# Attention: two heads tile by tile in turn, short key tiles side by side, the product with V in two parts

## The diff under test

Two neighbouring heads are now worked on in turn, tile by tile (tile j of head 2p, then tile j of head 2p + 1). Four heads of q, k and V are held instead of three and two. The weights of the two tiles lie side by side in one buffer of 1152 columns, so that the short key blocks of both, 64 columns each, are transposed together as one block of 128; V is laid out to match. The two column halves of TensorE hold the two heads' products, which are turned back by two short transpositions instead of a product with the folding matrix. The product with V of a pair of tiles runs in two parts: half its key blocks after the even iteration's transposition, the rest in the odd iteration before it. The gate's partial products run in odd iterations. Router steps come at other tiles, and GpSimd loads heads in pairs.

```diff
--- before.py
+++ after.py
@@ -59,7 +59,9 @@
     NG = TT // GT
     GW = GT * P
     UNITS = 2 * FC
-    HEADS_IN = 3
+    HEADS_IN = 4
+    PT = 2 * NT
+    PAIRS = NHEAD // 2
     PRE = NB * 2
     assert PRE == NCH
 
...
         k_lo = sb("k_lo", [P, HEADS_IN, S], F32R, a)
-        v_sb = sb("v_sb", [P, 2, KB + 1, DH], F32, a)
-        pt = sb("pt", [P, 2, KB, P], F32, a)
-        ot = sb("ot", [P, NT + 2, P], F32, a)
-        fold = sb("fold", [P, DH], F32, a)
+        v_sb = sb("v_sb", [P, HEADS_IN, KB + 1, DH], F32, a)
+        pt = sb("pt", [P, 3, KB, P], F32, a)
+        ot = sb("ot", [P, NT + 1, P], F32, a)
         gate_t = sb("gate_t", [P, NT, P], F32, a)
...
@@ -214,26 +215,41 @@
             return ps[:, 2 * i, 510:512]
 
         T_BANK, O_BANK = 6, 7
+        LAST_BANK = [0, 1, 2, 3, T_BANK]
         SUM_AT = P + 2 * NE
 
-        def tail_of(t):
-            return NT + t % 2
-
-        def sums_of(t):
-            return t % NT
-
-        def back_at(t):
-            h, m = divmod(t - 3, NT)
-            return (h - 1, range(2 * m, min(2 * m + 2, NT))) if m < 3 else None
-
-
-        X_AT = 7
-        PART_AT = X_AT + 2
+        def head_of(at):
+            pair, i = divmod(at, PT)
+            return 2 * pair + i % 2
+
+        def rows_at(at):
+            return at % PT // 2
+
+        def weights_of(at):
+            return p_sb[:, at // 2 % 2, at % 2 * S:(at % 2 + 1) * S]
+
+        def evicted(at):
+            return 3 * (at // 2) + at % 2
+
+        def sums_of(u):
+            return u % NT
+
+        def back_at(at):
+            pair, i = divmod(at - PT - 2, PT)
+            if pair < 0:
+                return None
+            if pair % (H // 2) >= H // 4:
+                return pair * NT + i if i < NT else None
+            return pair * NT + i // 2 if i % 2 == 0 else None
+
+
+        X_AT = 8
+        PART_AT = X_AT + 3
         GATE_AT = PART_AT + 4
         G_DONE = GATE_AT + 2 * (NT - 1)
         RANK_AT = G_DONE + 12
-        assert G_DONE == 4 * NT + 1
-        ROUTE_AT = G_DONE - 1
+        EXP_AT, GAP_AT = 24, 30
...
-                n = b * H + h
+            def load_pair(p):
+                if 2 * p >= HEADS_IN:
+
+                    pool.wait_ge(sm["qk_done"], CREDIT + PT * (p - 1))
+                for n in (2 * p, 2 * p + 1):
+                    s = n % HEADS_IN
+                    pool.dma_start(q_pair[:, s, 0:S], q2[n:n + 1, :, :]).then_inc(hi_loaded[s], 16)
+                    pool.dma_start(k_hi[:, s, :], k2[n:n + 1, :, :]).then_inc(hi_loaded[s], 16)
+                pool.dma_start(w_hi[:, p * CH:(p + 1) * CH], chunks[p:p + 1, :, :]).then_inc(w_hi_ld[0], 16)
+
+            def split_head(n):
...
-                    split_head(b, h, route)
-                if route and not more:
-                    pool.wait_ge(sm["idx_ready"], CREDIT + b)
-                    carry_wait(pool, b - 1)
-                    scatter(x_rows[(b - 1) % 2], 0, 2 * NT)
-
-            split_head(0, 0)
-            split_heads(0, False, True)
-            for b in range(1, NB - 1):
-                split_heads(b, True, True)
-            split_heads(NB - 1, True, False)
+                    split_chunk(lo, lo % 2, slice(lo * CH, (lo + 1) * CH))
+                split_head(2 * p + 1)
+                if b > 1 and g == 0:
...
                 def evict(t):
-                    j = t % NT
-                    r = rows_of(j)
-
-                    act.wait_ge(sm["pt_done"], CREDIT + b * TILES + t + 1)
-                    if t > 1 or route:
-                        act.wait_ge(sm["pv_done"], CREDIT + b * TILES + t - 1)
+                    at = b * TILES + t
+                    r = rows_of(rows_at(at))
+
+                    act.wait_ge(sm["pt_done"], CREDIT + at + 1)
+                    if at > 2:
+                        act.wait_ge(sm["pv_done"], CREDIT + (at - 3) // 2 + 1)
                     if route and PART_AT <= t <= PART_AT + 2 * (NT - 1) and (t - PART_AT) % 2 == 0:
                         act.wait_ge(sm["part_done"], CREDIT + (b - 1) * NT + (t - PART_AT) // 2 + 1)
                         copy(gate_t[:, (t - PART_AT) // 2, :], ps[:, O_BANK, 2 * P:3 * P], "gate_ev")
-                    if t > 1 or route:
-                        both = slice(sums_of(t - 2), tail_of(t) + 1, tail_of(t) - sums_of(t - 2))
+                    if at > 2 and at % 2 == 1:
+                        u = (at - 3) // 2
+                        both = slice(sums_of(u), NT + 1, NT - sums_of(u))
                         copy(ot[:, both, :], ps[:, O_BANK, 0:2 * P].rearrange("p (a r) -> p a r", a=2), "ev_done")
-                    else:
-                        copy(ot[:, tail_of(t), :], ps[:, O_BANK, P:2 * P], "ev_done")
-                    copy(pt[:, t % 2, :, 0:r], ps[:, T_BANK, :].rearrange("p (k r) -> p k r", k=KB)[:, :, 0:r], "ev_done")
+                    elif at % 2 == 1:
+                        copy(ot[:, NT, :], ps[:, O_BANK, P:2 * P], "ev_done")
+                    copy(pt[:, at % 3, :, 0:r], ps[:, T_BANK, :].rearrange("p (k r) -> p k r", k=KB)[:, :, 0:r], "ev_done")
 
                 if not route:
                     exp(0)
...
             def bc(x):
                 return x.unsqueeze(2).to_broadcast([P, NT, NE])
...
@@ -814,34 +821,37 @@
                 def mask(t):
 
                     dve.wait_ge(sm["exp_done"], CREDIT + b * TILES + t + 1)
-                    dve.wait_ge(sm["pt_done"], CREDIT + b * TILES + max(t - 1, 0))
+                    at = b * TILES + t
+                    dve.wait_ge(sm["pt_done"], CREDIT + max(at - 2 - at % 2, 0))
                     nc.vector.scalar_tensor_tensor(
-                        out=p_sb[:, t % 2, 0:S].rearrange("p (a n) -> p a n", a=2), in0=score(b * TILES + t),
+                        out=weights_of(at).rearrange("p (a n) -> p a n", a=2), in0=score(b * TILES + t),
                         scalar=stat[:, slot(b * TILES + t), 1:2], in1=e_sb[:, t % 2, :].rearrange("p (a n) -> p a n", a=2),
                         op0=ALU.is_ge, op1=ALU.mult,
-                        accum_out=row_sum[:, (t // NT) % 2, t % NT:t % NT + 1]).then_inc(sm["mask_done"], 1)
-
-                def invert(h):
-
-                    dve.wait_ge(sm["mask_done"], CREDIT + b * TILES + NT * (h + 1))
-                    if b * H + h > 1:
-
-                        dve.wait_ge(sm["o_done"], CREDIT + 3 * (b * H + h - 1))
-                    link(nc.vector.tensor_scalar(row_den[:, :], row_sum[:, h % 2, :], 1e-9, None, ALU.add))
-                    nc.vector.reciprocal(row_rcp[:, h % 2, :], row_den[:, :]).then_inc(sm["inverted"], 1)
-
...
+                def invert(pair, place):
+                    heads = slice(2 * pair % HEADS_IN, 2 * pair % HEADS_IN + 2)
+                    den = place.rearrange("p (a j) -> p a j", a=2)
...
+
+                        dve.wait_ge(sm["o_done"], CREDIT + NT * (pair - 1))
+                    link(nc.vector.tensor_scalar(den, row_sum[:, heads, :], 1e-9, None, ALU.add))
+                    nc.vector.reciprocal(row_rcp[:, heads, :], den).then_inc(sm["inverted"], 1)
+
+                def normalize(u, sums):
+                    pair, j = divmod(u, NT)
+                    of, g = divmod(pair, H // 2)
+                    r, n = rows_of(j), 2 * pair % HEADS_IN
+                    dve.wait_ge(sm["inverted"], CREDIT + pair + 1)
+                    if g == 0 and of > 1:
+
+                        dve.wait_ge(sm["scattered"], 16 * 2 * NT * (of - 1))
+                    quarters = x_rows[of % 2][0:r, j, :].rearrange("p (a c k i) -> p a c k i", a=2, c=DH // Q, k=KC)
                     nc.vector.tensor_tensor(
-                        quarters[:, :, c:c + DH // Q, (h % H) * DH // P, :],
-                        sums[0:r, 0:hi - lo, :].rearrange("p j (c i) -> p j c i", i=Q),
-                        row_rcp[0:r, h % 2, lo:hi].unsqueeze(2).unsqueeze(3).to_broadcast([r, hi - lo, DH // Q, Q]),
+                        quarters[:, :, :, g, :], sums[0:r, :, :].rearrange("p a (c i) -> p a c i", i=Q),
+                        row_rcp[0:r, n:n + 2, j:j + 1].unsqueeze(3).to_broadcast([r, 2, DH // Q, Q]),
                         ALU.mult).then_inc(sm["o_done"], 1)
 
...
-                def back(place, h, j):
-                    r = rows_of(j)
-                    return pe.matmul(place[0:r, :], ot[:, j, 0:r], fold[:, :], start=True, stop=True)
+                def back(places, u):
+                    r = rows_of(u % NT)
+                    for a in range(2):
+                        part = slice(a * DH, (a + 1) * DH)
+                        tr = pe.transpose(places[a][0:r, :], ot[part, sums_of(u), 0:r], ident[part, part])
+                    return tr
 
                 def scores(t):
-                    h, j = divmod(t, NT)
-                    s = (b * H + h) % HEADS_IN
+                    at = b * TILES + t
+                    n, j = head_of(at), rows_at(at)
+                    s = n % HEADS_IN
                     if j == 0:
 
```

(162 more changed lines are left out.)

74 lines of the change are left out of this document (32 added, 42 removed).

## The program it belongs to

```python
scale = 1.0 / np.sqrt(q.shape[-1])
scores = scale * np.matmul(q, k.transpose(0, 1, 3, 2))
thresh = np.max(scores, axis=-1, keepdims=True) - tau
scores = np.where(scores >= thresh, scores, -1000000000.0)
scores = scores - np.max(scores, axis=-1, keepdims=True)
attn = np.exp(scores)
attn = attn / (np.sum(attn, axis=-1, keepdims=True) + 1e-09)
return np.matmul(attn, v).astype(np.float32)
...
logits = x @ w_gate
noise_scale = np.log1p(np.exp(x @ w_noise))
noisy_logits = logits + noise_scale * noise
top2 = np.argpartition(-noisy_logits, 2, axis=1)[:, :2]
```

## The kernel as it stood

| | |
|---|---|
| time, median of 3 (lowest to highest) | 1374.82 us (1374.74 to 1375.32) |
| time of the profiled execution; its span | 1373.73 us; 1372.2 us |
| granted TensorE clock, mean | 0.986 |
| busy: TensorE, VectorE, ScalarE, GpSimd | 95%, 68%, 35%, 30% |
| first matmul of the scores starts | 12.46 us |
| split of k into its low part (L410), mean of one | 1.41 us |
| split of a weight chunk (L381), mean of one | 2.41 us |
| load of k_raw, issue to landing | 3.4 us |

### Its profile

The page is one execution under the profiler, slowest core; times in us unless marked ns, Lnnn a source line. Parts: engine busy times, 40 slices in busy tenths (PEclk is TensorE's granted clock), DMA queues, the critical chain, the costliest instruction groups (busy, mean ns, idle before and its releaser), DMA issues.

```text
span 1372.2 us, 25482 instructions
## 1 busy us (share of the span) xinstructions
PE 1303.7 (95%) x7906; PEld 1091.9 (80%) x7907; DVE 937.0 (68%) x2211; ACT 486.7 (35%) x952; POOL 416.6 (30%) x367
## 2 busy tenths in 40 slices
PE   6999999999964999999999999998799999999999
PEld 5888888888852887877877878876689898989897
DVE  6887897887954898898888988953434343434333
ACT  4667667667640221121111212211122222222222
POOL 5443454464322505234153351503610101010000
PEclk9999999999997999999999999999899999999999
DMA  5544456464325545647656475415401010101000
GB/s 171 164 127 138 131 157 183 122 204 154 91 70 182 172 159 177 199 152 246 198 170 205 161 238 191 168 39 182 132 14 56 16 52 15 54 17 52 18 6 23
DMA packets 86384, 171.72 MB, mean 125 GB/s; under 512 B 11184, under 2 KB 38064, under 8 KB 86320
## 3 DMA queue, kind: packets, MB, share of 16 engines
q0 software_dynamic: 25776, 79.70, 18.2%
q1 hardware_dynamic: 28432, 67.31, 15.2%
q10 hardware_dynamic: 32112, 23.87, 5.9%
HBM read 143.28 MB, written 27.53 MB: 124 GB/s over the span
## 4 chain that ended last, share of the span: by engine, by line
PE 76%; DVE 9%; DMA 7%; issue 3%; POOL 2%; ACT 1%; ACTq 1%; DVEq 0%; POOLq 0%; SPq 0%
PE ps L1120 6%; PE ps L1135 5%; PE ps L1283 5%; PE ps L1265 5%; PE ps L1281 5%; PE ps L1266 5%; PE ps L1282 5%; PE ps L1267 5%; DMA xb<-x_routed 4%; PE ps L1220 4%; PE ps L1207 4%; PE ps L1209 4%; PE ps L1222 4%; PE ps L1221 4%; PE ps L1208 4%; DVE ps L947 3%
## 5 line engine op out<-in xcount | busy, mean ns | idle before, releaser
L947 DVE STREAM_TRANSPOSE ps<-ps 32x256 f32<-32x256 f32 x656 | 304.9, 465 | 13.1 <-PE ps L1209 3.0
L381 POOL TENSOR_TENSOR w_lo<-w_raw,w_hi 128x1024 fp32r<-128x1024 f32 x80 | 192.0, 2406 | 189.5 <-DMA w_hi<-chunks 123.0
L799 DVE TENSOR_REDUCE row_max<-ps 128x1 f32<-128x576 f32 x160 | 120.8, 755 | 54.1 <-PE ps L1112 51.8
L1220 PE MATMUL ps<-w_hi,ht_hi 128*128 x344 | 137.2, 399 | 6.1 <-DVE ht_lo L956 6.1
L1014 DVE TENSOR_SCALAR g_raw<-ex 128x384 f32<-128x384 f32 x96 | 36.4, 379 | 151.8 <-ACT ex L651 151.8
L1207 PE MATMUL ps<-w_hi,xb_hi 128*128 x344 | 136.7, 397 | 3.5 <-DVE xb_lo L940 3.5
L525 ACT ACTIVATE e_sb<-ps,stat,exp_scale 128x576 f32<-128x576 f32 x160 | 134.1, 838 | 14.9 <-DVE stat L810 14.8
L1209 PE MATMUL ps<-w_hi,xb_lo 128*128 x344 | 136.5, 397 | 0.0
L1222 PE MATMUL ps<-w_hi,ht_lo 128*128 x344 | 136.5, 397 | 0.0
L1221 PE MATMUL ps<-w_lo,ht_hi 128*128 x344 | 135.3, 393 | 0.0
L1208 PE MATMUL ps<-w_lo,xb_hi 128*128 x344 | 135.3, 393 | 0.0
(11 more groups left out here) (191 smaller groups left out, 2497.7 us busy)
## 6 DMA issues: line engine op xcount, KB each, us to landing
w_raw<-chunks SPq DMA_DIRECT2D x80, 512.0 KB, 3.6
w_hi<-chunks POOLq DMA_DIRECT2D x16, 2048.0 KB, 13.0
xb<-x_routed ACTq DMA_DIRECT2D x176, 64.0 KB, 2.1
y_routed<-y_sb ACTq DMA_DIRECT2D x43, 256.0 KB, 2.6
k_raw<-k SPq DMA_DIRECT2D x32, 288.0 KB, 3.4
q_pair<-q POOLq DMA_DIRECT2D x32, 288.0 KB, 3.2
k_hi<-k POOLq DMA_DIRECT2D x32, 288.0 KB, 3.7
w_hi<-chunks POOLq DMA_DIRECT2D x16, 512.0 KB, 5.8
```

Source lines behind the costliest of these rows:

```text
L381: nc.gpsimd.tensor_tensor(w_lo[:, col], w_raw[:, s, :], w_hi[:, col].bitcast(F32), ALU.subtract).then_inc(sm["chunk_lo"], 1)
L947: tr = nc.vector.transpose(ht[32 * c:32 * c + 32, :, rows], h_banks(par)[rows].rearrange("p n (k c i) -> p (n k) c i", c=4, i=32)[:, :, c, :])
L1220: pe.matmul(ps[:, Y_BANK, :], ht_hi[:, k, :], w_hi[:, at], start=(k == 0), stop=False)
```

## Measured

Run time went up by 1.2%.

| | before | after |
|---|---|---|
| time, median (lowest to highest) | 1374.78 us (1373.20 to 1375.32) | 1390.85 us (1385.84 to 1393.12) |
| ratio to before, 95% interval | | 1.0117 (1.0094 to 1.0139) |
| profiled execution: its time; its span | 1373.73 us; 1372.2 us | 1389.63 us; 1388.1 us |
| granted TensorE clock, mean | 0.986 | 0.978 |
| start of the last tile's row maximum | 387.07 us | 402.34 us |

A forecast was written before the change was run, and what follows sets the result against it. TensorE was taken to bound the attention stage. A net 0.3 us saved in each of 80 pairs, 24 us in all, against about 6 us lost at the start, gave 1375 less 18, or 1357 us, range 1343 to 1373.

The forecast's parts named there:

- saving of 0.62 us: TensorE in attention, per pair of tiles: tails 0.37 us, one transposition 0.12 and the way back 0.13 less, together 0.62.
- new wait: Even iterations: TensorE waits some 0.35 us per pair for ScalarE's eviction, as transpositions and scores cover 1.32 of 1.67 us.
- the start: Head 1 must be split before tile 1, behind a chunk's split and a raw load: about 6 us later.
- VectorE has room: Attention stage: VectorE, busy 91 of 110 us between 240 and 350 us, can take the change; no cost was put on it.
- Two tails side by side: Product with V: a pair of tails side by side takes 0.25 us instead of 0.62 for two lone tails, saving 0.37.
- One transposition fewer: TensorE, per pair of tiles: one of ten transpositions goes, saving 0.12 us.
- Way back: Turning products back, per pair: two short transpositions at 0.12 us each replace the 0.37 us fold, 0.13 us less.
- The way named for the other side: ScalarE reaches the eviction only after an exp: wait up to 0.84 us longer per pair; with 0.5 more, about 1397 us.

## Looking back

### Why the prediction was wrong

The forecast was 1357 us, 18 faster, in a range of 1343 to 1373; measured were 1390.85 us against 1374.78. It rested on TensorE as the bound, a saving of 0.62 us for each of 80 pairs of tiles, a new wait of 0.35 us in each, 6 us lost at the start, and "VectorE has room".

Measured at the start of attention's last tile, the time was 33.3 us over the forecast. The second halves of the three batches that have the router of the batch before beside them (a half is 20 tiles, 10 pairs) make up 26.0 of it: 17.0 us slower than before, where the saving forecast for each pair would have made them 9 faster. The other pairs make up 6.0 (7.5 us gained for 13.5), the start with its first ten tiles 1.3.

**The main cause: beside the router VectorE no longer keeps up, TensorE waits for it, and TensorE's clock halves.** The step that failed is "VectorE has room", which was read from busy time in mid attention and put at nothing in the sum; the moved router steps had no term either. The router of a batch is 39 short operations on VectorE, which the change packs into fewer tiles, while GpSimd now loads and splits heads in pairs at the same place. In those halves TensorE waited 4.5, 6.0 and 1.9 us for VectorE's masked weights, where it had waited 0.3 us in each before, and then ran at the lower of its two clock levels for some 4 us in batch 1 and some 7 in batches 2 and 3. Two things hold VectorE up. One is a collision: four router operations lasted 1.09 to 1.86 us instead of 0.2, each ending 0.05 to 0.06 us after a split of GpSimd ended, two in batch 1 and two in batch 2. The other is the bunch itself: TensorE had waited 1.64 us before the first of the four began, and batch 3, where GpSimd splits nothing, lost 4.3 us as well, of which spacing the steps out gave 2.8 back.

Three runs bear it out, by the start of the last tile of attention, which was at 387.07 us before and at 402.34 us after the change. With the router steps spaced as before and GpSimd's splits beside them cut to one column it was at 389.24 us: 13.1 of the 15.3 us are given back, no short operation is held and the clock stays at 1.00 there. With the steps spaced and the splits left in it was at 403.53 us: the loss only moved to later tiles, where five operations were held for 1.10 to 1.99 us in batch 1 alone. With the splits cut and the steps bunched it was at 397.27 us. So spacing alone gives back nothing, cutting alone 5.1 us and both together 13.1. The whole kernels took 1374.68, 1389.61 and 1381.00 us, ratios to before of 1.0012, 1.0105 and 1.0046, for 1.0117 after the change.

How the 13.1 us divide can be estimated. Read in pieces of 2 us, the granted clock is 0.56 and 0.58 in batch 1, 0.66, 0.50, 0.50 and 0.63 in batch 2, and 0.70, 0.50, 0.50 and 0.59 in batch 3. Against 1.00 that is 4.3 pieces less, or 8.6 us of TensorE at full speed; in the run with both edits the clock never falls there. The waits for VectorE went from 12.4 to 8.9 us, 3.5 less. So the larger part of what the two edits give back is the halved clock that the waits bring with them.

The Trainium skill, page "SBUF — State Buffer", section "Who interferes with whom", says that a VectorE instruction with two SBUF inputs contends with a GpSimd instruction that reads SBUF, and that the second to issue is blocked for the whole of the other. The traces agree: the router operations held in the changed kernel and with the steps spaced (L756, L761, L762, L765, all with two SBUF inputs) end 0.05 to 0.07 us after the split they waited for, while the one that makes the masked weights (L826), with one input in PSUM and one in SBUF, never takes over 0.82 us, though 46 of its 160 instances in the changed kernel start while a split runs. By that rule the place of the steps had to be checked against GpSimd's timeline, which the prediction didn't do.

**The saving per pair was half of what was said, and the new wait was larger.** Where no router steps run, ten tiles gained 0.8 us on average, 0.17 per pair, where 0.3 was forecast (0.62 less 0.35 is 0.27; the rounding alone adds 2.4 us to the 24). In ten tiles without any wait for VectorE, before or after, the gain is 0.6 us, from 22.4 to 21.8, or 0.12 per pair. Term by term:

- Two tails side by side: 0.25 us forecast for four passes, 0.32 measured (99.86 to 100.18), as much as one lone tail before. And the first part of the product with V, cut off by itself, took 0.59 us (98.05 to 98.64) for the eight passes that took 0.49 before. The product of a pair went from 1.60 to 1.40 us, where 0.37 less was forecast.
- One transposition fewer: 0.12 us forecast, nothing measured. Four transpositions after the wait take 0.55 us (97.50 to 98.05), five without one 0.52.
- Way back: 0.13 us less forecast. Two short transpositions take 0.21 us where they count (93.94 to 94.15) for 0.37 before, 0.16 less; in even iterations they hide in the wait, and all of the 0.37 goes.
- The wait: 0.35 us forecast, 0.58 measured (1.82 less 0.52 and 0.72). TensorE waits for the bank that takes the four full key blocks (the short block goes to the bank of the product) to be copied out. From the first transposition to the end of that copy it is 1.67 us, as forecast, but the transpositions cover 0.52 of it and not 0.60 (the 0.60 was read up to a product with the folding matrix that followed), and TensorE starts 0.15 us after that end. A full pair so takes 4.50 us, as much as two full tiles and a fold before (2 x 2.04 + 0.37 = 4.45). What ten tiles gain comes from their short pair, 1.60 + 2.16 = 3.76 us; before, ten tiles in 22.4 us left 22.4 - 4 x 4.45 = 4.6 for the two short ones.

That this wait counts is shown: with the transposed blocks evicted first, so that TensorE waits for one copy fewer, each pair outside the router's halves lost 0.27 us of it (1.82 to 1.55), and the kernel took 1376.53 us instead of 1390.85, a ratio to before of 1.0007 for 1.0117. In the router's halves, where VectorE sets the pace, the same edit gained nothing (153.9 us for 152.9).

**The start was about right.** Some 6 us forecast; tile 1's scores start at 20.02 us, behind a chunk's split and head 1's, where they started at 13.56 before. The first ten tiles gave back less of that than forecast: 5.8 us were left at tile 10, for 4.5.

**The way named for the other side was not the one that came.** It was said that ScalarE might reach the eviction only after an exponential. In the trace ScalarE had been idle for 1.50 us before the eviction at 100.98; a slow end with another cause was not foreseen. That 1390.85 us lies near the 1397 us named for that way is chance.

What stays open: the division between halved clock and idle time above is an estimate, as no run changed one without the other. And with no collision and the steps spaced, TensorE still waits about 3 us for VectorE in each of these halves, and they take 0.3 to 1.2 us more per ten tiles than before. Which part of VectorE's new work does that, no run took apart.

### What to carry to other kernels

Side work that has slack in every engine's sum can still cost: lay the timelines of VectorE and GpSimd over each other at the tiles where it runs, and look for short operations that are long. When steps are moved, or GpSimd's loads are regrouped, check both at once, since moving one alone can merely shift the collision (1390.85 to 1389.61 us). A wait costs more than its length when TensorE's clock halves behind it. And in a software pipeline with one transposition bank, put the copy that frees it first: that reorder was worth 14 us here.

### What the runs showed of the hardware

- A VectorE operation that GpSimd holds shows no idle time before it. Its own duration grows, from 0.20 us up to 2.5 us, and its end follows the end of GpSimd's operation by 0.02 to 0.07 us.
- A short VectorE operation with one input is held as well, where both sides are in SBUF. In the kernel before, the sum of the row's denominator was:

```profile
51.41 2.52 DVE L830 TENSOR_SCALAR row_den<-row_sum 128x5 f32<-128x5 f32 x1
```

  It takes 0.17 us elsewhere, and was held six times. This one began during a split of GpSimd (50.17 to 51.57) and ended only after the next (51.54 to 53.89). After the change the same sum writes to PSUM, over ten columns, and none of its 16 instances is held, though nine begin while a split runs. One of them, and the split:

```profile
131.68 0.16 DVE L840 TENSOR_SCALAR ps<-row_sum 128x10 f32<-128x10 f32 x1
```

```profile
130.57 1.41 POOL L421 TENSOR_TENSOR k_lo<-k_raw,k_hi 128x576 fp32r<-128x576 f32 x1 [1.29 <-DMA k_hi<-k]
```

  The Trainium skill, page "SBUF — State Buffer", section "Who interferes with whom", says that such one-input operations can enter modes that use both ports, and then contend with GpSimd, and its section "SBUF: two separate sides" that the one that starts first holds the pair for its whole duration. That the sum is held agrees with this. The order does not fit as simply: by the profile the held sum was there 0.13 us before the second split began, and the split went first all the same (spans on GpSimd are rough).
- TensorE's granted clock fell to half after a stretch of 2 us in which it had been busy for 0.00 us in the changed kernel. With the splits out of the way and the steps bunched it fell after two such stretches with 1.54 and 1.70 us, within one with 1.22. It then stayed there for 3 to 14 us, though TensorE was busy 2.00 of 2.00 us in much of that. In the kernel before, busy for 109.38 of 110 us, it stayed at 1.00 through these stretches.
